# Mixture-of-experts layer in chunks of 416 tokens, with each layer's stationary operand chosen anew

### What does this kernel compute?

```python
    logits = x @ w_gate
    noise_scale = np.log1p(np.exp(x @ w_noise))
    noisy_logits = logits + noise_scale * noise
    top2 = np.argpartition(-noisy_logits, 2, axis=1)[:, :2]
    ...
    for e in range(E):
        for k in range(2):
            mask = top2[:, k] == e
            h = np.maximum(x[mask] @ w1[e], 0.0)
            out[mask] += top2_w[mask, k, None] * (h @ w2[e])
```

### Which lines change?

Each expert's tokens are taken in chunks of up to 416. A chunk is 4 tiles of 104 places, so every expert has one chunk here, 8 in all.
- First layer: w1 is stationary, in pieces of 128 x 128, and the tokens move, 416 columns. The hidden layer comes out with its features on the partitions, so nothing of it is turned. For each of 8 pieces f of the hidden layer there are 4 x 3 matmuls into one of two PSUM banks. ACT takes the ReLU and the high part at once, DVE the low part with one `scalar_tensor_tensor`.
- Second layer: the 104 tokens of a tile are stationary, w2 moves as before: 4 x 8 x 3 matmuls of 512 columns. ACT weights the results of tiles 0 and 2, DVE those of tiles 1 and 3.
- The next chunk's rows are turned in four pieces c of 4 transposes each: c = 0 after tile 0, c = 1 after tile 1, c = 2 and 3 after tile 3.
- `rows`, `y_rows`, `take` and `give` have four places each; `held` is gone. POOL loops once for each chunk and issues 4 gathers, then 4 scatters.
- The loop over experts is written out eight times. A weight's raw values lie where its low part will be (`w_raw` is the second half of the room `w_plain`), so there are two whole rooms and no separate raw buffers. SP loads the four quarters of an expert together, once the expert two before it is done.
- Routing: a place is numbered over all chunks, so `right` has 60 columns in place of 8 x 12, and `left` 104. SP stores x during attention (`store_x`), expert 0's quarters 2 and 3 are loaded there too, and quarters 0 and 1 at the start of routing.
- Four soft weights, not two, are loaded during the last expert (`EARLY`).

The core of the diff:

```diff
+        self.TILES = 4
+        self.TILE = 104
+        self.CHUNK = self.TILES * self.TILE
+        self.CHUNKS = (2 * self.TOK + self.E * self.CHUNK) // self.CHUNK
+        self.COLS = self.CHUNKS * self.TILES
+        self.STEPS = -(-self.TOK // self.CHUNK) - 1
...
+            def store_x(unit):
+                sp.wait_ge(x_done, 2 * unit + 2)
...
+                sp.dma_start(rows, x_all[:, 1 + unit, :, :]).then_inc(shared.x_stored, 16)
...
+                store_x(unit - 2)
+            for q in (2, 3):
+                shared.load_quarter(sp, w1, w2, 0, q)
+            for unit in range(s.UNITS - 2, s.UNITS):
+                store_x(unit)
...
+            for q in (0, 1):
+                shared.load_quarter(sp, w1, w2, 0, q)
             sp.wait_ge(gate_clear, 1)
             sp.dma_start(wg[:, :, 0:E], w_gate.rearrange("(c p) e -> p c e", p=P)).then_inc(gate_loaded, 16)
...
-            for u in range(s.UNITS):
...
-                sp.dma_start(rows, x_all[:, 1 + u, :, :]).then_inc(x_stored, 16)
-            for j in range(2, 4):
-                shared.load_quarter(sp, w1, w2, 0, j)
...
+            step(v.scalar_tensor_tensor(rank[:, :, :], row3(offs[:, :]), float(s.CHUNK), rank[:, :, :], ALU.mult, ALU.add))
...
-            step(v.tensor_tensor(cmp[:, :, :], both(place).rearrange("p (a c) -> p a c", c=1).to_broadcast([P, 2 * NT, s.CT - 1]),
...
-            step(v.tensor_reduce(both(col), cmp[:, :, :], AX.X, ALU.add))
+            step(v.tensor_scalar(both(near), both(place), 1.0 / s.TILE, 0.5 / s.TILE - 0.5, ALU.mult, ALU.add))
+            step(v.tensor_scalar(both(near), both(near), ROUND, None, ALU.add))
+            step(v.tensor_scalar(both(col), both(near), ROUND, None, ALU.subtract))
...
-                    v.tensor_tensor(value_e[:, a, j, :, :], oh[j][:, :, :], col3(value[:, a, j, :]), ALU.mult)
...
+                if e >= 2:
+                    n, off = chunk_range(sp, regs, e - 1)
+                    sp.wait_ge(y_done, off * KC)
+                sp.wait_ge(cut_lo, e * 4)
                 for q in range(4):
                     shared.load_quarter(sp, w1, w2, e, q)
-            shared.load_soft(sp, v1)
+            n, off = chunk_range(sp, regs, E - 1)
+            sp.wait_ge(y_done, off * KC)
+            for u in range(shared.EARLY):
...
+            with pool.Fori(0, total) as i:
+                g = chunk_of(i)
+                pool.wait_ge(gathered, g * GATHER + GATHER)
                 pool.sem_inc(waits_over, 1)
+                nc.gpsimd.tensor_copy(take[:, :], list_rows[0:TL, ds(g * TT + TT, TT)]).then_inc(idx_ready, 1)
+                pool.wait_ge(idx_ready, g * 2 + 2)
+                pool.wait_ge(x_turned, g * KC + KC)
                 pool.sem_inc(waits_over, 1)
+                for t in range(TT):
+                    gather(t).then_inc(gathered, 16)
+                pool.wait_ge(added, g * GATHER + 16)
                 pool.sem_inc(waits_over, 1)
+                nc.gpsimd.tensor_copy(give[:, :], list_rows[0:TL, ds(g * TT, TT)]).then_inc(idx_ready, 1)
+                pool.wait_ge(idx_ready, g * 2 + 3)
+                for t in range(TT):
+                    pool.wait_ge((y_ok_a, y_ok_b)[t % 2], g * 2 + (t // 2 + 2))
+                    pool.sem_inc(waits_over, 1)
+                    nc.gpsimd.indirect_dma_start(out=dram["y"], out_offset=bass.IndirectOffsetOnAxis(ap=give[:, t:t + 1], axis=0),
+                                                 in_=y_rows[:, t, :], in_offset=None, compute_op=ALU.add).then_inc(added, 16)
...
+            def turn_x(g, c):
+                if c >= 2:
+                    pe.wait_ge(x_lo_ok, g * KC + (c - 1))
+                for t in range(TT):
+                    last = nc.tensor.transpose(x_ps[c % 2][:, t * TL:(t + 1) * TL], rows[:, t, c * P:(c + 1) * P], k["ident"][0:TL, 0:TL])
                 last.then_inc(x_turned, 1)
+            def first_layer(out, par, at, kc, first, last):
+                hi, lo = w_hi[par][:, at:at + P], w_lo[par][:, at:at + P]
+                nc.tensor.matmul(out, hi, x_hi[:, kc, :], start=first, stop=False)
+                nc.tensor.matmul(out, lo, x_hi[:, kc, :], start=False, stop=False)
+                return nc.tensor.matmul(out, hi, x_lo[:, kc, :], start=False, stop=last)
+            def second_layer(t, par, f, first, last):
+                at, tile = W1C + f * DM, slice(t * TL, (t + 1) * TL)
+                hi, lo = w_hi[par][:, at:at + DM], w_lo[par][:, at:at + DM]
+                nc.tensor.matmul(y_ps[t], h_hi[:, f, tile], hi, start=first, stop=False)
+                nc.tensor.matmul(y_ps[t], h_hi[:, f, tile], lo, start=False, stop=False)
+                return nc.tensor.matmul(y_ps[t], h_lo[:, f, tile], hi, start=False, stop=last)
...
+            for e in range(E):
+                par = e % 2
+                n, off = chunk_range(pe, regs, e)
+                pe.wait_ge(cut_lo, e * 4 + 2)
+                with pe.Fori(0, n) as i:
+                    g = chunk_of(off + i)
+                    pe.wait_ge(x_lo_ok, g * KC + KC)
+                    for f in range(FC):
+                        if f >= 2:
+                            pe.wait_ge(h_lo_ok, g * FC + (f - 1))
+                        for kc in range(KC):
+                            last = first_layer(h_ps[f % 2], par, kc * F + f * P, kc, kc == 0, kc == KC - 1)
+                        last.then_inc(h_done, 1)
+                    pe.wait_ge(cut_lo, e * 4 + 4)
+                    for t in range(TT):
+                        pe.wait_ge((y_ok_a, y_ok_b)[t % 2], g * 2 + 1)
                         for f in range(FC):
+                            if t == 0 and f >= FC - 2:
+                                pe.wait_ge(h_lo_ok, g * FC + (f + 1))
+                            last = second_layer(t, par, f, f == 0, f == FC - 1)
                         last.then_inc(y_done, 1)
+                        if t == 0:
+                            pe.wait_ge(gathered, g * GATHER + 2 * GATHER)
+                        for c in {0: (0,), 1: (1,), 3: (2, 3)}.get(t, ()):
+                            turn_x(g + 1, c)
...
+            def chunk(g, e, i):
+                for f in range(FC):
+                    act.wait_ge(h_done, g * FC + (f + 1))
+                    nc.scalar.activation(h_hi[:, f, :], h_ps[f % 2], ACT.Relu).then_inc(h_hi_ok, 1)
+                    if f == 5:
+                        cut(e, i, 0)
+                for t in range(TT):
+                    for c in {0: (0,), 1: (1,), 3: (2, 3)}.get(t, ()):
+                        turn_hi(g + 1, c)
+                    if t % 2 == 0:
+                        if t == 0:
+                            act.wait_ge(added, g * GATHER + 16)
+                        act.wait_ge(y_done, g * TT + (t + 1))
+                        nc.scalar.activation(y_rows[:, t, :], y_ps[t], ACT.Copy, scale=list_weights[0:TL, ds(g * TT + t, 1)]).then_inc(y_ok_a, 1)
+                    if t < 3:
+                        cut(e, i, t + 1)
...
-    EARLY = 2
-    PIECES = 4
+    EARLY = 4
```

More of the change, by code:

```diff
@@ L845, in experts @@
-        idx_link = sem("idx_link")
+        shared.hold_second(ctx)
+        w_hi, w_lo = shared.w_hi, shared.w_lo
+        rows = sb("rows", [TL, TT, DM])
+        x_hi, x_lo = sb("x_hi", [P, KC, N], F32R), sb("x_lo", [P, KC, N], F32R)
+        h_hi, h_lo = sb("h_hi", [P, FC, N], F32R), sb("h_lo", [P, FC, N], F32R)
+        y_rows = sb("y_rows", [TL, TT, DM])
+        take, give = sb("take", [TL, TT], I32), sb("give", [TL, TT], I32)
+        psum = ctx.enter_context(nc.psum_tensor("psum_c", [P, 8, 512], F32))
@@ L868, in round_start, with chunk_of @@
-        def round_start(i):
-            return nc.s_assert_within(i * (2 * QC), 0, 2 * QC, skip_runtime_bounds_check_because="i < ROUNDS")
+                    for reg, low, high in zip(regs, (1, e), (s.STEPS + 1, s.CHUNKS - 1))]
+        def chunk_of(g):
+            return nc.s_assert_within(g, 0, s.CHUNKS - 1, skip_runtime_bounds_check_because="the routing makes no more chunks")
+        registers = lambda eng, name: [eng.alloc_register(f"{name}_{x}") for x in ("chunks", "before")]
         @block.sync
@@ new lines, in _, with gather @@
+            n, off = chunk_range(pool, regs, E - 1)
+            total = off + n
+            def gather(t):
+                return nc.gpsimd.indirect_dma_start(out=rows[:, t, :], out_offset=None, in_=dram["x"],
+                                                    in_offset=bass.IndirectOffsetOnAxis(ap=take[:, t:t + 1], axis=0))
+            nc.gpsimd.tensor_copy(take[:, :], list_rows[0:TL, 0:TT]).then_inc(idx_ready, 1)
+            pool.wait_ge(idx_ready, 1)
+            for t in range(TT):
+                gather(t).then_inc(gathered, 16)
@@ L932, in _ @@
+            pool.wait_ge(gathered, total * GATHER + GATHER)
+            pool.wait_ge(added, total * GATHER + 16)
         @block.tensor
         def _(pe):
-            def product(out, a_hi, a_lo, par, at, first, last):
```

(21 more changed lines are left out.)

402 lines of the change are left out of this document (140 added, 262 removed).

### Where does the old version spend its time?

How to read it: one execution, slowest core, us unless ns; L and a number is a source line. 1 busy time by engine, 2 the same in 40 slices (tenths; PEclk the granted TensorE clock), 3 DMA queues, 4 the chain that set the end, 5 groups by cost and what they waited for, 6 DMA issues and landing times. The chain is left out here.

```text
span 839.1 us, 11556 instructions
## 1 busy us (share of the span) xinstructions
PE 707.9 (84%) x3932; PEld 527.5 (63%) x3933; DVE 407.3 (49%) x630; ACT 326.9 (39%) x573; POOL 255.2 (30%) x374
## 2 busy tenths in 40 slices
PE   3899999999999704889898989989899899467757
PEld 2776676776776504668687868868687788343212
DVE  5677777677676285344535352545426222114102
ACT  5676676676676430333333331424224111021001
POOL 8852742743700441232323232232322222000000
PEclk9999999999999957899999899999999999778978
DMA  8302202202110620672717171545427521199993
GB/s 211 118 1 57 57 2 57 54 4 57 52 69 1 177 78 5 168 229 41 234 38 237 37 237 37 133 142 136 140 37 237 138 50 37 25 369 407 386 386 157
DMA packets 70190, 105.71 MB, mean 126 GB/s; under 512 B 29648, under 2 KB 37840, under 8 KB 69776
## 3 DMA queue, kind: packets, MB, share of 16 engines
q1 hardware_dynamic: 62400, 86.17, 30.6%
q0 software_dynamic: 7760, 19.14, 10.9%
HBM read 87.47 MB, written 17.83 MB: 125 GB/s over the span
## 5 line engine op out<-in xcount | busy, mean ns | idle before, releaser
L414 DVE TENSOR_REDUCE row_max<-psum_a 128x1 f32<-128x768 f32 x96 | 91.8, 956 | 49.9 <-PE psum_a L501 49.0
L1036 DVE TENSOR_TENSOR h_lo<-psum_c,h_hi 128x512 fp32r<-128x512 f32 x56 | 38.7, 692 | 157.5 <-ACT h_hi L1006 82.7
L329 ACT ACTIVATE probs<-psum_a,row_max 128x768 f32<-128x768 f32 x96 | 86.6, 903 | 33.4 <-DVE row_max L414 32.5
L501 PE MATMUL psum_a<-parts 96*128 96x384 f32 (+1 forms) x384 | 93.5, 366 | 3.1 <-DVE parts L392 3.0
L511 PE MATMUL psum_a<-ident,probs 128*128 128x128 f32 x576 | 82.1, 276 | 2.8 <-DVE p_t L418 2.5
L907 POOL DMA_INDIRECT y_sums<-y_rows,give x30 | 47.6, 1588 | 107.6 <-DVE y_rows L1056 104.8
L511 PEld LDWEIGHTS psum_a<-ident,probs 128*128 128x128 f32 x576 | 68.9, 141 | 10.2 <-DVE p_t L418 4.4
L501 PEld LDWEIGHTS psum_a<-parts 96*128 96x128 f32 (+1 forms) x384 | 64.0, 194 | 12.6 <-issue 8.4
L527 PE MATMUL psum_a<-p_t,soft_early 128*64 128x384 f32 x384 | 68.8, 494 | 0.4 <-issue 0.4
L1004 ACT ACTIVATE hid<-psum_c 128x512 f32<-128x512 f32 x28 | 16.8, 598 | 129.1 <-PE psum_c L938 129.1
L325 ACT ACTIVATE p_t<-psum_a 128x384 f32<-128x384 f32 x96 | 47.0, 489 | 37.6 <-PE psum_a L511 37.1
(11 more groups left out here) (238 smaller groups left out, 1427.6 us busy)
## 6 DMA issues: line engine op xcount, KB each, us to landing
w_raw<-in_moe_w SPq DMA_DIRECT2D x32, 1024.0 KB, 7.7
soft_slot<-in_moe_w SPq DMA_DIRECT2D x12, 2048.0 KB, 19.8
soft_early<-in_moe_w SPq DMA_DIRECT2D x8, 512.0 KB, 5.2
soft_early<-in_moe_w SPq DMA_DIRECT2D x2, 2048.0 KB, 11.5
y_sums<-zeros POOLq DMA_DIRECT2D x13, 256.0 KB, 4.0
soft_early<-in_q SPq DMA_DIRECT2D x16, 192.0 KB, 3.9
soft_early<-in_k SPq DMA_DIRECT2D x16, 192.0 KB, 4.1
soft_early<-in_v SPq DMA_DIRECT2D x16, 192.0 KB, 2.5
```

Source lines behind the costliest of these rows:

```text
L329: nc.scalar.activation(probs[step % RING][:, :, :], sc[step % 2], ACT.Exp, bias=row_max[:, step % 4:step % 4 + 1], accum_out=den[:, step % ...
L414: nc.vector.tensor_reduce(row_max[:, step % 4:step % 4 + 1], sc[step % 2], AX.XY, ALU.max, negate=True).then_inc(max_done, 1)
L501: last = nc.tensor.matmul(sc[step % 2][:, c, :], a[par][:, h, t * P:(t + 1) * P], b[par][:, h, c * HALF * P:(c + 1) * HALF * P], start=(i ...
```

### How fast was the old version?

| | us |
|---|---|
| median of 3 runs (843.87 to 850.49) | 849.32 |
| the profiled execution | 841.22 |
| its span, first to last instruction | 839.1 |
| PE busy | 707.9 |
| DVE busy | 407.3 |
| ACT busy | 326.9 |
| POOL busy | 255.2 |
| mean granted TensorE clock | 0.932 |

### What was expected?

PE was taken to bound the experts block, slowed by late gathers; experts -37.0, start +5, routing +3.3, tail +2.4, soft mixture -4.9, attention 0 sum to -31.2, so 849.3 becomes 818 us, range 806 to 840.

### What happened to the run time?

New time over old: 0.965, so faster.

The changed kernel takes **817.72 us** (median of four runs, 814.14 to 819.7), the kernel before 846.73 us beside it (843.87 to 850.49): a ratio of 0.965, 95% interval 0.959 to 0.971. The forecast was 818 us. The two profiled executions lie 21.1 us apart in span (839.1 and 818.0), the medians 29.0: the profiled execution of before is faster than every run of its median, and that of after is the slowest of its four.

What follows compares the result with a forecast made beforehand.

Steps and rivals of the forecast that it cites:

- What bounds the kernel: Experts block: PE sets its time; 39.7 us of 383.3 go to seven late gathers' waits (23.5) and slow clock spells (16.2).
- A chunk of 43.4 us: Experts block, each of eight chunks: first layer 18.1, second layer 21.7, transposes 1.9, chunk end 1.65 us.
- Nearly all of the gain is the late gather's: Experts block: of the forecast -37.0 us, nearly all from the late gather, pure PE work staying about the same.
- The rival of the clock at chunk ends: Experts block: clock falls after each chunk end's idleness, +12 us, 830 in all; chance 0.15.
- Start, +5: Start of the experts block: four gathers and four turns before the first matmul cost +5 us, between 3 and 7.
- Routing, +3.3: Routing stage: later noise values +5.3, barrier +0.5, list building and other edits -2.5 us; +3.3 in all.
- the term of +5.3 for the noise values: Routing: 2 MB of weights and a 0.4 MB store ahead on SP's queue make PE's noise values 5.3 us later.
- Soft mixture, -4.9: Soft mixture: two more weights loaded early save 10.6 us of transfer, but the queue runs dry, so about 5 us gained.
- the 15.7 MB ahead end at about 41 now and at 31 then: Soft mixture: loads ahead of the second-layer weights end at 31 us, not 41; those weights may be asked for only at 36.
- 5.3 us for 2 MB: Weight loads: transfer time read from the earlier trace and used for the routing and soft mixture terms.
- Attention, 0: Attention: q and k loads come about 7 us later but stay hidden, with some 3 us to spare; cost 0.
- an end of attention later than 277: Attention: named as a sign that the prediction is wrong, with its end after 277 us.

Runs made afterwards that it cites:

- e10: Kernel before with POOL's order alone changed: the next gather no longer waits for the scatter's landing, one more column keeps row numbers; 805.19 us, ratio 0.951.
- e6: Changed kernel with POOL holding back the next chunk's gathers until PE has done the present chunk's first layer; 859.74 us, ratio 1.015.
- e1: Kernel before with DVE's piece of the weight cut moved from ahead of the y_rows result to behind it; 826.9 us, ratio 0.980.
- e3: Changed kernel with pieces 2 and 3 of the next chunk's x turned behind tile 2 of the second layer, not tile 3; 805.16 us.
- e2: Changed kernel with SP's gate and noise loads put ahead of the first two quarters of the first expert's weights; 811.89 us.
- e7: Changed kernel with two soft weights loaded early under the last expert, not four; 817.22 us.
- the control: Changed kernel plus two register operations an expert on each engine that keep its load counts from going below 0; 817.17 us.
- e9: Kernel before with the cut moved behind y_rows and POOL's gather no longer waiting for the scatter's landing; 810.1 us, ratio 0.956.

### Why was the prediction right, and where it was not?

- **What bounds the kernel.** Right in size: 39.7 us of the experts block lie in late gathers and their slow spells; taking them away alone gives 42 (e10; 36.1 in the block of the profiled executions), putting them back costs 42.6 (e6). Wrong in its cause, the sentence on the earlier trace rows: "because the pieces of the weight cut stand ahead of it; POOL can issue the next gather only then". The cut alone, moved away, gives 20 us (e1), and left in place costs nothing once POOL doesn't wait for its scatter (e10). The forecast held all the same, since the change takes away the landing from the gather's chain too: its gathers stand ahead of the wait for `added`, with a place of their own for the numbers. That the change freed this link, which I hadn't seen, is luck. With one place for both, my reasoning would have given the same 818; by e1 and e6 it would most likely have been wrong, though no run tries it.
- **A chunk of 43.4 us.** Right to 0.05 us: first layer 18.25 us (0.190 a matmul, 0.189 forecast), chunk end 1.66 by e3 (1.65 forecast), no wait for `rows` inside, clock 1.00. "Nearly all of the gain is the late gather's" holds more strongly than I wrote it: e10 has a shorter block than the changed kernel (347.2 us from first product to last `y_rows`, 341.76 to 688.92, where the changed one has 349.6) and a shorter way to it.
- **The rival of the clock at chunk ends** falls: 7 waits of 1.37 us, none followed by a lower clock; the waits of 2.9 to 3.2 us in e6 were.
- **Start, +5.** +3.9, within its bounds; the gathers were issued 1.30 us apart and not 1.37, and the last one landed at 345.26, where PE began to turn at 345.30.
- **Routing, +3.3.** The step that failed is the term of +5.3 for the noise values: the wait grew by 4.6 us, near what I had, but the idle time then reached 6.5 us, and what followed ran at the half clock (0.58 in the mean, 1.00 in the first line of the earlier trace rows), some 3 us more by e2. The clock had fallen just ahead of this wait, as shown under e2; the wait kept it down. I had asked of every wait in the experts block whether a slow spell follows, and not of this one. The term should have been some +8: 4.6 and the spell. The start of the block, for which I took +0.5, was 0.9 later (PE waits 1.91 us there, 0.99 before). e2, which still waits 1.8 us, takes 5.3 of it back by the medians and 7.4 by the first product.
- **Soft mixture, -4.9.** The term that failed worst. The last weight landed 83.9 us after the block's start and not 85.5: -1.6, and e7 shows no more than that. The place in the sum is "the 15.7 MB ahead end at about 41 now and at 31 then": this was so (42.4 and 32.0), and the queue ran dry for 4.5 us. The gain went where I had taken 5.3 us for 2 MB throughout. SP's issues of second-layer weights in the changed kernel, and in the kernel before:
```profile
749.38 10.50 SPq L1139 DMA_DIRECT2D w_plain<-in_moe_w  x4
```
```profile
771.07 2.08 SPq L1157 DMA_DIRECT2D soft_early<-in_moe_w  x2
```
  Of these weights the first landed 8.5 us after its issue (757.83), the second 6.5 us behind it, and the others 5.3 to 5.4 apart. With 5.4 for each, 4 us went into the first two. In the kernel before, where the queue was still full, the first landed 5.4 us behind the load ahead of it. The other +2.4 of the stage is PE's last product (12.92 us and 10.58 before, at a lower clock). It isn't put down to the change: the control, the same kernel but for its counts, has 10.6 there, and of two kernels made from the one before, e10 has 10.6 and e9 12.9.
- **Attention, 0.** The q and k weights landed by 144.7 and PE asked at 146.6: 2 us to spare, not 3. I had named an end of attention later than 277 as a sign of being wrong. It came at 277.9, but before it was at 277.0 and in the control at 275.0, so a limit so close to what was there tells nothing.

The sum of the terms missed the profiled pair by 10 us (-31.2, and -21.1 came), and the medians by 2. A part of the good agreement is thus chance: the two terms that failed are 8.6 of these 10 (2.4 of it the last product's), and the pair of profiles lies 8 us closer than the medians do. That 818 was met to 0.3 is chance as well: I took 31.2 off a median of 849.3, and measured were 29.0 off one of 846.7.

### What carries over to other kernels?

When an engine's queue issues a gather late, follow its own instructions back one loop, through the place (here four bytes for each partition) that it must not overwrite, before you put it down to the instruction that the profile shows finishing last. Of a change that does several things, ask which single one breaks the chain: here one more column of row numbers gave more than the new tiling. And once a wait of PE's is worked out at 3 us or more, add a slow spell to it, wherever in the kernel it stands.

### What I had not expected of the hardware

- A small scatter took 7.6 us to land beside a weight load (issued 358.06, landed 365.67 in the kernel before), and 4.7 at least over the kernel. Its landing, not its 1.6 us on POOL, is what a loop that reuses its operands pays.
- POOL's own instructions stretch while DVE cuts weights: in e1 the gather takes 2.91 us beside the cut of 4.48 (1.00 in the earlier trace rows), and in the kernel before a copy of one column takes 1.79 us beside a cut (DVE's L1031 from 364.36 to 368.89), 0.18 without one. The Trainium skill says so ("GPSIMD Engine Reference", section "Specifications"): the engine's ways into SBUF are shared with VectorE, with contention where a VectorE instruction has two inputs in SBUF. The cut reads `w_raw` and `w_hi`, both in SBUF, and the trace agrees.
- A wait of 1.37 us left the clock at 1.00 seven times, and one of 3.1 us (mean of eight) costs 2.2 us more behind it. At 1.9 us both are seen: the kernel before kept 1.00 around its wait for the noise, and in the changed kernel the clock fell to 0.58 in the two us behind the wait of 1.91 us at the start of routing. What decides there wasn't tried.
